# First two gathers of the expert stage indexed by the permutation itself, with a held weight split and idle TensorE products

## The edit

Three edits. The first two gathers take their indices straight from `perm_u`, without the copy to `idx`; a copy of one column behind them carries a semaphore. VectorE waits for that semaphore before it starts the first half of the weight split. TensorE runs products of a constant tile into an unused bank: 80 before it waits for `perm_u`, 20 after the transposes of the first half, 24 after those of the second; nothing reads them.

```diff
+    IDLE = (80, 20, 24)
 ...
-            gather_tile(0)
+            for h in range(2):
+                eng.sem_inc(gather_go, 1)
+                eng.indirect_dma_start(out=x_rows[h][:, :], out_offset=None, in_=x_tok,
+                                       in_offset=bass.IndirectOffsetOnAxis(ap=perm_u[:, h:h + 1], axis=0)).then_inc(half_in[h], 16)
+                eng.sem_inc(idx_ok[0], 1)
+            eng.tensor_copy(idx[:, 3:4], perm_u[:, 1:2]).then_inc(first_asked, 1)
 ...
-            def tile_transposed(t):
+            def keep_busy(n):
+
+                for _ in range(n):
+                    eng.matmul(bank3[:, 0:P], all_one[:, :], all_one[:, :], start=True, stop=True)
+
+            def tile_transposed(t, idle=(0, 0)):
                 for h in range(2):
                     eng.wait_ge(half_in[h], 16 * t + 16)
 ...
                     last.then_inc(xT_full[h], 1)
+                    keep_busy(idle[h])
 ...
+            keep_busy(IDLE[0])
             eng.wait_ge(perm_ok, 1)
-            tile_transposed(0)
+            tile_transposed(0, IDLE[1:])
             up_tile(0)
 ...
+            eng.wait_ge(first_asked, 1)
             cut_up_lo(1, [0])
```

More of the change, by code:

```diff
@@ L392, in attention_moe_solu_kernel @@
         gather_go = sem("gather_go")
+        first_asked = sem("first_asked")
         half_in = [sem(f"half_in{h}") for h in range(2)]
```

## What the kernel has to compute

```python
x = np.ascontiguousarray(attn_out.transpose(0, 2, 1, 3)).reshape(B * S, H * D)   # 4608 x 512
logits = x @ w_gate + modality_bias[modality_id]
e_idx = np.argmax(logits, axis=1)
for e in range(E):                                   # E = 8
    mask = e_idx == e
    h = np.maximum(x[mask] @ w1[e], 0.0)             # 512 -> 1024
    out[mask] = gate_w[mask, None] * (h @ w2[e])     # 1024 -> 512
# then: h = x @ w_in; solu = h * softmax(h); layer norm; @ w_out
```

## Baseline

| what | value |
|---|---|
| median of 3 runs | 1143.12 us (1136.62 to 1144.2) |
| profiled execution, its own time | 1143.77 us |
| span in the profile | 1142.0 us |
| TensorE (PE) busy | 1060.4 us, 93% |
| VectorE (DVE) busy | 544.1 us, 48% |
| ScalarE (ACT) busy | 381.2 us, 33% |
| GpSimd (POOL) busy | 333.3 us, 29% |
| mean granted TensorE clock | 0.962 of full speed |
| chain that ended last | PE 90%, DVE 3%, DMA 2%, POOL 1%, issue 1% |

### Its profile

The page is one execution under the profiler, slowest core; times in us unless marked ns, Lnnn a source line. Parts: engine busy times, 40 slices in busy tenths (PEclk is TensorE's granted clock), DMA queues, the critical chain, the costliest instruction groups (busy, mean ns, idle before and its releaser), DMA issues.

```text
span 1142.0 us, 20423 instructions
## 1 busy us (share of the span) xinstructions
PE 1060.4 (93%) x7378; PEld 923.6 (81%) x7378; DVE 544.1 (48%) x1381; ACT 381.2 (33%) x608; POOL 333.3 (29%) x347
## 2 busy tenths in 40 slices
PE   2699998289999999999999999999999999999994
PEld 1588887179999999999999988888888888888883
DVE  2466467841114111211421136676677677677662
ACT  2365564221224122211421123333333343343341
POOL 1799840436247630100111001112122121221210
PEclk9699899589999999999999999999999999999997
DMA  9899912383116111121111111111111111111100
GB/s 242 205 228 266 285 73 84 157 332 144 40 37 196 54 46 37 46 58 46 37 37 55 38 38 47 37 46 40 43 46 37 46 43 39 46 38 45 46 28 19
DMA packets 42551, 97.77 MB, mean 86 GB/s; under 512 B 11920, under 2 KB 11920, under 8 KB 42000
## 3 DMA queue, kind: packets, MB, share of 16 engines
q1 hardware_dynamic: 19648, 48.76, 15.0%
q0 software_dynamic: 9952, 28.92, 8.2%
q10 hardware_dynamic: 12912, 19.54, 4.7%
HBM read 64.63 MB, written 32.58 MB: 85 GB/s over the span
## 4 chain that ended last, share of the span: by engine, by line
PE 90%; DVE 3%; DMA 2%; POOL 1%; issue 1%; SPq 1%; ACT 1%; POOLq 0%; DVEq 0%; ACTq 0%
PE bank L905 6%; PE bank L906 6%; PE bank L907 6%; PE bank L992 6%; PE bank L922 6%; PE bank L921 6%; PE bank L926 6%; PE bank L973 6%; PE bank L968 6%; PE bank L969 6%; PE bank L993 6%; PE bank L997 6%; PE bank L802 4%; PE bank L776 3%; PE bank L787 3%; PE bank L983 3%
## 5 line engine op out<-in xcount | busy, mean ns | idle before, releaser
L1456 DVE SCALAR_TENSOR_TENSOR reluT_lo<-bank,reluT_hi 128x512 fp32r<-128x512 f32 x76 | 51.9, 690 | 312.3 <-ACT reluT_hi L1173 310.6
L905 PE MATMUL bank<-xT_hi,w_hi 128*128 128x256 f32 x608 | 172.9, 284 | 1.6 <-DVE xT_lo L1449 1.6
L906 PE MATMUL bank<-xT_lo,w_hi 128*128 128x256 f32 x608 | 172.9, 284 | 0.0
L907 PE MATMUL bank<-xT_hi,w_lo 128*128 128x256 f32 x608 | 172.8, 284 | 0.0
L921 PE MATMUL bank<-w_hi,reluT_hi 128*128 128x512 f32 x304 | 120.2, 395 | 0.0
L905 PEld LDWEIGHTS bank<-xT_hi,w_hi 128*128 128x128 f32 x608 | 117.5, 193 | 2.7 <-issue 2.0
L922 PE MATMUL bank<-w_lo,reluT_hi 128*128 128x512 f32 x304 | 118.5, 390 | 0.0
L906 PEld LDWEIGHTS bank<-xT_lo,w_hi 128*128 128x128 f32 x608 | 117.5, 193 | 0.7
L907 PEld LDWEIGHTS bank<-xT_hi,w_lo 128*128 128x128 f32 x608 | 117.5, 193 | 0.0
L992 PE MATMUL bank<-wout_hi,hidT_hi 128*128 128x512 f32 x288 | 116.2, 404 | 0.4 <-ACT hidT_hi L1255 0.4
L993 PE MATMUL bank<-wout_lo,hidT_hi 128*128 128x512 f32 x288 | 113.2, 393 | 0.0
(11 more groups left out here) (195 smaller groups left out, 2012.7 us busy)
## 6 DMA issues: line engine op xcount, KB each, us to landing
raw<-in_moe_w_dram SPq DMA_DIRECT2D x6, 2048.0 KB, 9.5
y_slot<-y_res ACTq DMA_DIRECT2D x38, 256.0 KB, 2.0
k_raw<-in_k_dram SPq DMA_DIRECT2D x12, 768.0 KB, 20.3
q_raw<-in_q_dram SPq DMA_DIRECT2D x64, 144.0 KB, 13.0
v_raw<-in_v_dram SPq DMA_DIRECT2D x8, 1152.0 KB
x_tok<-x_pair ACTq DMA_DIRECT2D x4, 2304.0 KB, 10.3
y_slot<-zero_row SPq DMA_DIRECT2D x1, 3584.0 KB, 34.3
win_raw<-in_moe_w_in_dram SPq DMA_DIRECT2D x1, 2048.0 KB, 15.2
```

Of the source, the lines that this page charges most:

```text
L905: eng.matmul(hT_bank[g][:, f % 2, :], w1_hi[:, c, chunk], xT_hi[:, c, :], start=(c == 0), stop=False)
L906: eng.matmul(hT_bank[g][:, f % 2, :], w1_hi[:, c, chunk], xT_lo[:, c, :], start=False, stop=False)
L907: last = eng.matmul(hT_bank[g][:, f % 2, :], w1_lo[:, c, chunk], xT_hi[:, c, :], start=False, stop=(c == KD - 1))
```

## Expected

A chain of short steps from perm_u to the first expert product bounds the kernel there, then TensorE. Gains of 3 + 1.5 + 0.3, less perhaps 0.3, about 4.5 us, gave 1138.5 us, range 1133 to 1143.5.

## On the chip

New time over old: 0.996, so close to no change.

Over 20 runs of each kernel the median went from 1141.11 to 1135.37 us, 5.7 us less. The ratio of the runs, which goes by their means (1140.7 and 1136.2 us), is 0.996, with a 95% interval of 0.9943 to 0.9978; of 1141 us that is 4.6 us, between 2.5 and 6.5.

A forecast was written before the change was run, and what follows sets the result against it.

The forecast's parts named there:

- The gathers: Before the first expert tile: second gather issued at 225.5 to 226 us, first product at about 231.8, 3 us gained.
- The clock: First 3.8 us of the up product run at the low clock; idle products raising it before give back 1.5 us.
- 0.3 in the sum beside it: Term added after 3 and 1.5 us without being named; perhaps 0.3 us was then taken off.
- the last transposes: Before the first expert product: some 0.5 us shorter if the idle products have raised the clock.
- The held split: VectorE's weight split, held until the gathers are issued, ends near 228 us, before it is needed.
- The way to the other side: First 80 products at low clock take about 8.5 us, delaying transposes; first product at about 236, kernel 1144.5 us.
- The second weight matrix: Requested about 3 us earlier, behind the gathers; the down product should not wait for it, or by under 1 us.

## Review

### Why the prediction was right

Main cause: the two gathers are issued 0.97 and 2.47 us after `perm_u` is written, where they were issued 3.19 and 5.41 us after, and TensorE is kept busy until their rows are there. So the first expert product starts 8.70 us after `perm_u`, where it started 11.54 us after, and the up product then runs at the full clock from its first product, 11.59 us in place of 13.31. That is 2.84 + 1.72 = 4.56 us. The ratio measured over 20 runs, 0.996, is 4.6 us (2.5 to 6.5); about 4.5 had been forecast. The mechanism is as forecast. That the numbers agree to a tenth is luck, as the second point says. The range, 1133 to 1143.5 us, also holds the time before, so it is the stretches, and not the time, that speak for the mechanism.

- **The gathers, forecast at 3 us.** With direct indices and the held split but no idle products the first product came 8.90 us after `perm_u`: they gave 2.64. The forecast kept a pause of 0.9 us between `perm_u` and the first issue; it measured 0.97. The second issue was put at 2.2 to 2.7 us after `perm_u`, and it came at 2.47.
- **The clock, forecast at 1.5 us in the up product, and 0.3 in the sum beside it; the last transposes were put at 0.5 us shorter.** The up product gave 1.72 in the pair of traces. The transposes went from 1.09 and 1.11 us to 0.63 and 0.61, but only 0.20 us of that reached the first product. The clock as cause was shown by leaving the idle products out: the up product then took 14.30 us and the clock stood at 0.50 in its first window. A second trace of the kernel before had 14.32 where the first had 13.31, so this term varies from 1.7 to 2.7 us, which the forecast did not see. On this the Trainium skill agrees (TensorE: Matmul & The Clock Gate, "Part 1: The HAM clock gate"): the default state is throttled and activity releases it, and the moment of the change differs from run to run. The forecast was worked out from the trace with 13.31; the four other traces with a cold start, of four kernels, had 14.09 to 14.32. Against them the whole change is worth some 5.3 to 5.6 us, which the interval of the 20 runs allows as well.
- **What the forecast lumped together.** It took the removal of the copies and the hold of the split as one. Direct indices alone, with the split free to start, brought the first product to 9.99 us after `perm_u`; the hold brought it to 8.90. The issue of a gather beside the split takes 2.31 us, without it 1.20, and so the hold is worth 1.1 us. The hold with the copies kept was not run; since it would also shorten the first copy, the two parts overlap, and by an estimate from the rows it would have moved the second issue about as far as the direct indices did. The rule that bears on it is in the Trainium skill (SBUF — State Buffer, "SBUF: two separate sides"): VectorE and GpSimd share a pair of ports, held exclusively for a whole instruction by a VectorE operation with two SBUF inputs against a GpSimd operation that reads SBUF. The trace agrees: the split has two such inputs, and before the change a 0.18 us copy that fell beside it took 2.18 us and ended 0.05 us after it.
- **The held split was forecast to end before it is needed.** It did, at 226.30 us of the trace after. But it and the steps behind it kept VectorE busy until 227.60, and the low parts of the rows had to wait for them. The first product starts 2.49 us after the second transposes, with the split not held 2.22. This is why the hold is worth 0.89 us in the whole change and 1.09 without idle products, and why the shorter transposes gave only 0.20 us.
- **The two parts are not independent, which the sum took for granted.** Up to the first expert product, 80, 20 and 24 idle products on the old gathers lost 0.38 us, direct gathers with the hold gained 2.64, and both together 2.84, which is 0.58 more than the sum. With the old gathers the 80 products ended 2.79 us before the data came, and behind that gap the clock fell: the second transposes took 1.10 us again. It is a matter of the fit: with 120 products in the place of the 80 the second transposes took 0.66 us, and the idle products gained 0.42 on the old gathers.
- **The way to the other side.** The forecast's strongest case against itself was that the first 80 run at the low clock throughout, take 8.5 us and push the transposes back. They took 6.52 us and ended 0.23 us before the first transposes began. But too many products do delay the transposes: with 160 in place of 80 the first product came 3.78 us later, and the kernel took 1142.75 us in its one timed run.
- **The second weight matrix** was forecast not to become a wait, or by under 1 us. From the transposes behind the up product to the first down product it takes 0.79 us before and after.
- **The absolute time.** 1138.5 us was forecast and 1135.37 measured. Some 2 us of the difference are the starting point: the three runs it was taken from had a median of 1143.12, and 20 runs of the same kernel have 1141.11. The other 1.1 us are small beside the spread of the runs, some 10 us for one kernel.

### What to carry to other kernels

A chain of short steps before a long TensorE stage is worth reading step by step: a copy of one column that takes ten times its usual 0.19 us points at a large operation on the neighbouring engine, and holding that operation back pays if its result is needed later, as long as what it pushes back on its own engine isn't needed first (here that cost 0.27 us). Idle products pay only if they reach nearly to the next real work and do not stand in front of it (a gap of 0.23 to 1.67 us between the 80 and the first transposes kept the clock here, one of 2.79 us did not); their number has to be fitted to the landing of the data, and fitted again when the wait changes. Look at the whole trace afterwards, since a change in the number of instructions can move a cost to a place hundreds of microseconds on.

### What the runs showed of the hardware

- Forty idle products more at 221 us brought a wait of 2.49 us at 666 us and a fall of the clock behind it. The stretch to the end grew from some 881 to 886.66 us, and a kernel whose first tile had gained 2.05 us was slower than before by 0.33% (0.13 to 0.52). With the 44 later products alone the same wait was there (2.57 us), with 0, 80, 124 or 204 it was not. As the wait begins, a packet of 0.02 MB moves on a DMA queue of kind "instruction", in these two traces and in none of the 12 others. That the one causes the other was not tested.
- The clock did not fall at once when TensorE stopped. After 2.79 us of idleness four transposes still ran at the full clock (0.63 us), and it fell during the work that followed them (the next four took 1.10 us). Near the end of the kernel, behind a wait of 2.94 to 2.98 us, the clock fell in 11 of 12 traces (20.47 to 21.71 us to the end) and stayed up in one (19.38).
- The up product that starts at the low clock took 13.31 and 14.32 us in two executions of one program, the one at the full clock 11.59 in both.
- The issue of an indirect DMA on GpSimd that started 1.05 us into a 2.28 us subtraction of VectorE took 2.31 us in place of 1.20, and ended 1.08 us after the subtraction.
